# Second expert layer: tiles of 64 rows in two column groups past an expert's first 128 rows, and the second tile's gather ahead of the first's

### What does this kernel compute?

```python
def _moe2_ref(x, w_skip, w_gate, w1, w2):          # N, D, E, F = 1536, 512, 8, 1024
    do_compute = x @ w_skip > 0
    out = x.copy()
    xc = x[do_compute]
    logits = xc @ w_gate
    e_idx = np.argmax(logits, axis=1)
    ...                                            # probs = softmax(logits)
    gate_w = probs[np.arange(len(xc)), e_idx]
    for e in range(E):
        mask = e_idx == e
        h = np.maximum(xc[mask] @ w1[e], 0.0)
        y[mask] = gate_w[mask, None] * (h @ w2[e])
    out[do_compute] = xc + y
    return out
```

### What was edited?

Past an expert's first 128 records a tile has 64 (`Q`). Its records are loaded twice, to partitions 0 to 63 and 64 to 127. Its hidden product has 64 columns instead of 128. Its output rows are computed in two column groups of TensorE: the first 256 output columns on partitions 0 to 63, the others on 64 to 127; two additions on VectorE follow instead of one, and the store has 64 rows. The table of tiles counts in steps of 64, for up to 30 tiles instead of 19. The records and the gather of tile 1 are issued ahead of those of tile 0.

```diff
+Q = P // 2
+NX2 = (N - P) // Q
+NT2 = E + NX2
...
-    c[:, C_STEP:C_STEP + 12] = P * np.arange(12)
-    c[:, C_STEP] = 1e9
+    c[:, C_STEP:C_STEP + NX2] = P + Q * np.arange(NX2)
...
+        if ahead == 2:
+            first(1)
         first(0)
-        if ahead == 2:
-            first(1)
         step(0)
...
         def gather(t):
-            gp.wait_ge(s_rl[t], 16)
+            gp.wait_ge(s_rl[t], 16 if t < E else 32)
+            if t == 1:
+                gp.wait_ge(K["s_f"], K["use"][("xt", E - 2, 1)] + 1)
             if t == 0:
                 gp.wait_ge(s_t, 1)
...
-            gp.indirect_dma_start(io["out"], bass.IndirectOffsetOnAxis(ap=recs[:, t, 1:2], axis=0),
-                                  ob[:, t % 2, :], None, bounds_check=N - 1, oob_is_err=False
+            n = P if t < E else Q
+            gp.indirect_dma_start(io["out"], bass.IndirectOffsetOnAxis(ap=recs[0:n, t, 1:2], axis=0),
+                                  ob[0:n, t % 2, :], None, bounds_check=N - 1, oob_is_err=False
...
         def first(t):
-            if t == 0:
+            if t == 1:
                 sp.wait_ge(K["s_rsl"], 16 * 2)
...
+            for r in HALVES:
+                sp.dma_start(recs[r, t, :], K["rec_d"][bass.ds(at, Q), :]).then_inc(s_rl[t], 16)
...
+            n = P if t < E else Q
             for k in range(KD):
-                ins = nc.tensor.transpose(psT[:, 0, k * P:(k + 1) * P], xg[:, t % NR, k * P:(k + 1) * P],
-                                          cst[:, C_ID:C_ID + P])
+                ins = nc.tensor.transpose(psT[:, 0, k * n:(k + 1) * n], xg[0:n, t % NR, k * P:(k + 1) * P],
+                                          cst[0:n, C_ID:C_ID + n])
...
-                        ins = nc.tensor.matmul(psH[q][:, f * P:(f + 1) * P],
+                        ins = nc.tensor.matmul(psH[q][:, f * n:(f + 1) * n],
                                                w1[:, k2 % 2, k, (4 * q + f) * P:(4 * q + f + 1) * P],
-                                               xT[:, t % 2, k, :], start=k == 0, stop=k == KD - 1)
+                                               xT[:, t % 2, k, 0:n], start=k == 0, stop=k == KD - 1)
...
+                for r, c in zip(HALVES, COLS):
+                    ins = nc.tensor.matmul(psY[t % 2][r, 0:DM // 2], hh[:, t % 2, f, 0:Q], w2[:, k2 % 2, f, c],
+                                           start=f == 0, stop=f == KF - 1)
...
+            for r, c in zip(HALVES, COLS):
+                ins = nc.vector.scalar_tensor_tensor(out=ob[0:Q, t % 2, c], in0=psY[t % 2][r, 0:DM // 2],
+                                                     scalar=recs[r, t, 2:3].bitcast(F32), in1=xg[r, t % NR, c],
+                                                     op0=ALU.mult, op1=ALU.add)
```

More of the change, by code:

```diff
@@ L36 @@
 C_FIRST = C_UP
-C_STEP, C_LT, C_END = 394, 406, 470
-NT2 = N // P + E - 1
+Q = P // 2
+NX2 = (N - P) // Q
+NT2 = E + NX2
+C_STEP, C_LT = 394, 394 + NX2
+C_END = C_LT + E * E
 C_EN = C_END + NT2
@@ L1353, in regroup @@
     cnt = sb("cnt2", [1, E], F32)
-    cmp12 = sb("cmp12", [1, E, NJ], F32)
+    more = sb("more", [1, E, NX2], F32)
     tiles = sb("tiles", [1, E], F32)
@@ L1429, in table @@
         link(dve, nc.vector.tensor_copy(cnt[:, :], psN[0:1, 0:E]))
-        link(dve, nc.vector.tensor_tensor(cmp12[:, :, :], cnt[:, :].unsqueeze(2).to_broadcast([1, E, NJ]),
-                                          cst[0:1, C_STEP:C_STEP + NJ].unsqueeze(1).to_broadcast([1, E, NJ]), ALU.is_gt))
-        link(dve, nc.vector.tensor_reduce(tiles[:, :], cmp12[:, :, :], AX.X, ALU.add))
+        link(dve, nc.vector.tensor_tensor(more[:, :, :], cnt[:, :].unsqueeze(2).to_broadcast([1, E, NX2]),
+                                          cst[0:1, C_STEP:C_STEP + NX2].unsqueeze(1).to_broadcast([1, E, NX2]), ALU.is_gt))
+        link(dve, nc.vector.tensor_reduce(tiles[:, :], more[:, :, :], AX.X, ALU.add))
         link(dve, nc.vector.tensor_tensor(lt[:, :, :], tiles[:, :].unsqueeze(1).to_broadcast([1, E, E]),
@@ L1445, in table @@
                                           ALU.subtract))
-        link(dve, nc.vector.scalar_tensor_tensor(out=tab[:, NT2:2 * NT2], in0=tab[:, 0:NT2], scalar=float(NJ),
+        link(dve, nc.vector.scalar_tensor_tensor(out=tab[:, NT2:2 * NT2], in0=tab[:, 0:NT2], scalar=float(N // Q),
                                                  in1=tab[:, NT2:2 * NT2], op0=ALU.mult, op1=ALU.add))
-        link(dve, nc.vector.tensor_scalar(tab[:, NT2:2 * NT2], tab[:, NT2:2 * NT2], float(P), float(P), ALU.mult,
+        link(dve, nc.vector.tensor_scalar(tab[:, NT2:2 * NT2], tab[:, NT2:2 * NT2], float(Q), float(P), ALU.mult,
                                           ALU.add))
@@ L1508, in experts2 @@
     NR = 4
+    HALVES, COLS = (slice(0, Q), slice(Q, P)), (slice(0, DM // 2), slice(DM // 2, DM))
     s_rl = [sem(f"record_loaded{t}") for t in range(NT2)]
@@ L1563, in step @@
                     rest(t)
-        first(0)
         if ahead == 2:
             first(1)
+        first(0)
         step(0)
@@ L1643, in first @@
                 sp.wait_ge(K["s_tab"], 1)
-            at = t * N if t < E else sp.value_load(tabi[0:1, NT2 + t - E:NT2 + t - E + 1], min_val=0, max_val=E * N - P)
-            sp.dma_start(recs[:, t, :], K["rec_d"][bass.ds(at, P), :]).then_inc(s_rl[t], 16)
+            if t < E:
+                sp.dma_start(recs[:, t, :], K["rec_d"][t * N:t * N + P, :]).then_inc(s_rl[t], 16)
+                return
+            at = sp.value_load(tabi[0:1, NT2 + t - E:NT2 + t - E + 1], min_val=0, max_val=E * N - Q)
+            for r in HALVES:
+                sp.dma_start(recs[r, t, :], K["rec_d"][bass.ds(at, Q), :]).then_inc(s_rl[t], 16)
         def body(t):
@@ L1664, in transposes @@
                 pe.wait_ge(s_tc, t)
+            n = P if t < E else Q
             for k in range(KD):
-                ins = nc.tensor.transpose(psT[:, 0, k * P:(k + 1) * P], xg[:, t % NR, k * P:(k + 1) * P],
-                                          cst[:, C_ID:C_ID + P])
+                ins = nc.tensor.transpose(psT[:, 0, k * n:(k + 1) * n], xg[0:n, t % NR, k * P:(k + 1) * P],
+                                          cst[0:n, C_ID:C_ID + n])
             ins.then_inc(s_t, 1)
         def hidden(t):
-            k2 = E + t
+            k2, n = E + t, P if t < E else Q
             pe.wait_ge(s_w1[k2 % 2], 16 * (k2 // 2 + 1))
@@ L1692, in rows @@
                     pe.wait_ge(s_hr, 2 * t + f // 4 + 1)
-                ins = nc.tensor.matmul(psY[t % 2][:, :], hh[:, t % 2, f, :], w2[:, k2 % 2, f, :],
-                                       start=f == 0, stop=f == KF - 1)
+                if t < E:
+                    ins = nc.tensor.matmul(psY[t % 2][:, :], hh[:, t % 2, f, :], w2[:, k2 % 2, f, :],
+                                           start=f == 0, stop=f == KF - 1)
+                    continue
+                for r, c in zip(HALVES, COLS):
+                    ins = nc.tensor.matmul(psY[t % 2][r, 0:DM // 2], hh[:, t % 2, f, 0:Q], w2[:, k2 % 2, f, c],
+                                           start=f == 0, stop=f == KF - 1)
             if last == KF:
@@ L1722, in copy @@
             act.wait_ge(s_t, t + 1)
-            nc.scalar.copy(xT[:, t % 2, :, :], psT[:, 0, :].rearrange("p (k n) -> p k n", k=KD)).then_inc(s_tc, 1)
+            n = P if t < E else Q
+            nc.scalar.copy(xT[:, t % 2, :, 0:n], psT[:, 0, 0:KD * n].rearrange("p (k n) -> p k n", k=KD)).then_inc(s_tc, 1)
         def relu(t):
             for q in range(2):
+                n = P if t < E else Q
                 act.wait_ge(s_h, 2 * t + q + 1)
-                nc.scalar.activation(hh[:, t % 2, 4 * q:4 * q + 4, :],
-                                     psH[q][:, :].rearrange("p (f n) -> p f n", f=4), ACT.Relu).then_inc(s_hr, 1)
+                nc.scalar.activation(hh[:, t % 2, 4 * q:4 * q + 4, 0:n],
+                                     psH[q][:, 0:4 * n].rearrange("p (f n) -> p f n", f=4), ACT.Relu).then_inc(s_hr, 1)
         tiles(act, copy, nothing, before=relu)
@@ L1739, in add @@
                 dve.wait_ge(s_st[t % 2], 16 * (t // 2))
-            nc.vector.scalar_tensor_tensor(out=ob[:, t % 2, :], in0=psY[t % 2][:, :],
-                                           scalar=recs[:, t, 2:3].bitcast(F32), in1=xg[:, t % NR, :],
-                                           op0=ALU.mult, op1=ALU.add).then_inc(s_o, 1)
+            if t < E:
+                nc.vector.scalar_tensor_tensor(out=ob[:, t % 2, :], in0=psY[t % 2][:, :],
+                                               scalar=recs[:, t, 2:3].bitcast(F32), in1=xg[:, t % NR, :],
+                                               op0=ALU.mult, op1=ALU.add).then_inc(s_o, 1)
+                return
+            for r, c in zip(HALVES, COLS):
+                ins = nc.vector.scalar_tensor_tensor(out=ob[0:Q, t % 2, c], in0=psY[t % 2][r, 0:DM // 2],
+                                                     scalar=recs[r, t, 2:3].bitcast(F32), in1=xg[r, t % NR, c],
```

(2 more changed lines are left out.)

### Where does the old version spend its time?

One profiled execution on the slowest core, in us unless ns is written; L12 is line 12 of the kernel. 1 busy time (PEld: TensorE's weight loads), 2 busy tenths in 40 slices (PEclk: granted clock), 3 DMA queues, 4 the chain that ended last, 5 costly groups with the idle time before them and its releaser, 6 DMA issues.

```text
span 667.6 us, 11473 instructions
## 1 busy us (share of the span) xinstructions
PE 638.4 (96%) x4400; PEld 501.5 (75%) x4400; DVE 361.9 (54%) x1117; ACT 292.0 (44%) x549; POOL 153.4 (23%) x149
## 2 busy tenths in 40 slices
PE   7999999999999999798999999999959889999996
PEld 4777677677777665387898898989959857767774
DVE  6877767677777768778786867863302220000000
ACT  5867676766776767233352534431111101111110
POOL 5440303132225704101010110102321123322110
PEclk9999999999999999989999999999969989999999
DMA  8975645455563100635372544538973669999940
GB/s 205 232 170 127 160 119 125 118 120 143 160 174 86 32 2 11 236 126 170 109 266 93 194 151 150 181 121 270 375 250 93 225 204 339 355 339 343 354 149 17
DMA packets 73757, 118.45 MB, mean 177 GB/s; under 512 B 33400, under 2 KB 36600, under 8 KB 73426
## 3 DMA queue, kind: packets, MB, share of 16 engines
q1 hardware_dynamic: 69298, 108.72, 53.4%
q0 software_dynamic: 4080, 8.93, 3.8%
q10 hardware_dynamic: 320, 0.01, 0.0%
HBM read 88.13 MB, written 12.36 MB: 151 GB/s over the span
## 4 chain that ended last, share of the span: by engine, by line
PE 86%; DVE 5%; DMA 3%; issue 2%; another core or an unknown queue 2%; ACT 1%; POOL 1%; SPq 0%; POOLq 0%; DVEq 0%
PE psB L1020 13%; PE psB L1034 11%; PE psB L320 9%; PE psB L305 9%; PE psB L1693 9%; PE psB L1679 9%; PE psA L290 6%; PE psA L292 5%; PE psB L1058 2%; PE psB L335 2%; PE psA L956 2%; PE psB L267 2%; PE psB L259 1%; DMA xg<-x_scratch,recs 1%
## 5 line engine op out<-in xcount | busy, mean ns | idle before, releaser
L440 DVE TENSOR_REDUCE mx<-psA 128x1 f32<-128x768 f32 x96 | 91.8, 957 | 45.7 <-PE psA L292 44.1
L508 ACT ACTIVATE prob<-psA,ebi,esc 128x768 f32<-128x768 f32 x96 | 95.8, 998 | 28.8 <-DVE ebi L386 28.8
L1020 PE MATMUL psB<-xgT,w 128*128 128x192 f32 x512 | 94.3, 338 | 0.3 <-ACT xgT L1103 0.3
L1020 PEld LDWEIGHTS psB<-xgT,w 128*128 128x128 f32 x512 | 86.1, 197 | 6.0 <-issue 5.6
L1034 PE MATMUL psB<-hT,w 128*128 128x192 f32 x512 | 88.2, 329 | 0.0
L1034 PEld LDWEIGHTS psB<-hT,w 128*128 128x128 f32 x512 | 82.7, 190 | 0.3
L305 PE MATMUL psB<-cst,prob 128*128 128x128 f32 x576 | 78.7, 273 | 0.3
L290 PE MATMUL psA<-kH,qT 128*128 128x384 f32 x192 | 74.3, 387 | 2.8 <-ACT kB L547 1.6
L559 ACT COPY pT<-psB 128x512 f32<-128x512 f32 x96 | 56.5, 589 | 40.5 <-PE psB L305 39.5
L305 PEld LDWEIGHTS psB<-cst,prob 128*128 128x128 f32 x576 | 67.6, 140 | 6.0 <-DVE pT L453 1.9
L1740 DVE SCALAR_TENSOR_TENSOR ob<-psB,recs,xg 128x512 f32<-128x512 f32 x9 | 6.8, 751 | 117.2 <-PE psB L1693 117.2
(11 more groups left out here) (263 smaller groups left out, 886.8 us busy)
## 6 DMA issues: line engine op xcount, KB each, us to landing
w<-in_moe_w SPq DMA_DIRECT2D x34, 2048.0 KB
kH<-hi SPq DMA_DIRECT2D x30, 192.0 KB, 3.5
q_in<-in_q SPq DMA_DIRECT2D x16, 192.0 KB, 3.7
k_in<-in_k SPq DMA_DIRECT2D x16, 192.0 KB, 4.1
v_in<-in_v SPq DMA_DIRECT2D x8, 384.0 KB, 3.4
x_scratch<-x_of_batch SPq DMA_DIRECT2D x2, 1536.0 KB, 7.0
x_scratch<-x SPq DMA_DIRECT2D x8, 384.0 KB, 8.3
qT<-hi SPq DMA_DIRECT2D x15, 192.0 KB, 3.5
```

Source lines behind the costliest of these rows:

```text
L440: nc.vector.tensor_reduce(mx[:, u:u + 1], psS[u % 2][:, :, 0:HALF], AX.XY, ALU.max).then_inc(s_dv, 1)
L508: nc.scalar.activation(prob[:, u % 2, :, :], psS[u % 2][:, :, 0:HALF], ACT.Exp, bias=ebi[:, u:u + 1], scale=esc[:, u:u + 1], accum_out=den ...
L1020: ins = nc.tensor.matmul(ps[:, (f % 2) * CAP:(f % 2 + 1) * CAP], w1[:, k % 2, d, f * P:(f + 1) * P], xgT[:, k % 2, d, :], start=d == 0, st ...
```

### How long did it take before?

| | us |
|---|---|
| median of 3 runs | 666.3 |
| profiled execution, its own time | 669.37 |
| span of the profiled execution | 667.6 |
| TensorE matmul busy | 638.4 (96%) |
| VectorE busy | 361.9 (54%) |
| ScalarE busy | 292.0 (44%) |
| GpSimd busy | 153.4 (23%) |
| second layer's tiles, first hidden matmul to end of span | 527.9 to 667.6 |

### What happened to the run time?

Faster: a run takes 0.82% less time than it did.

| | before | after |
|---|---|---|
| median, runs of the first comparison | 666.7 us (4 runs) | 661.0 us (4 runs, 660.47 to 663.0) |
| ratio, 95% interval | | 0.9918 [0.9892, 0.9944] |
| profiled execution, its own time | 669.37 us | 663.0 us |
| span of the profiled execution | 667.6 us | 661.2 us |

What follows compares the result with a forecast made beforehand. The prediction took TensorE as the limit where the change acts, in the second layer. From 666.3 us it took 3.4 for the output rows and 3.6 for the earlier gather, giving 659.3 us, range 657.3 to 662.8.

Steps and rivals of the forecast that it cites:

- One further tile of 64 rows is enough: Second layer, the one expert over 128: under 64 rows left, so again one further tile, now of 64 rows.
- The output rows halve, minus 3.4 us: Last tile's output rows: half as many columns in two column groups side by side, 6.88 us becomes about 3.45.
- The hidden product gains nothing from half the columns: Last tile's hidden product, 7.14 us before: no gain expected from half the columns, as the weight load sets the pace.
- The gather in time, minus 3.6 us: Second tile's start: 2.4 us wait nearly vanishes, row matmuls gain another 1.6; up to 4.2 with transposes, 3.6 counted.
- The additions cost 0.1 us and a smaller store gives it back: Kernel's end: two half-width VectorE additions instead of one cost about 0.1 us, a smaller store gives about that back.
- The strongest way to slower: Last tile: short matmuls let TensorE's clock fall to half over 10.6 us, time about 670 us; chance of slower 0.04.

### Why was the prediction right, and where a term of it was off?

The change made the kernel faster by 5.7 us in the first comparison (666.7 to 661.0 us) and by 7.0 us in a second one with more runs (668.05 to 661.02 us, ratio 0.9897). The prediction said 7.0 us less, 659.3 us from a start of 666.3, in a range of 657.3 to 662.8. That its sum and the second comparison both come to 7.0 is in part luck, as its terms were off in both directions: the gather's 3.6 us was 4.28, the output rows' 3.4 was 3.25, and 0.17 us at the end and 0.14 ahead of the last tile were lost where it counted nothing.

**The main cause is two separate savings on TensorE, which limits the second layer.** The earlier gather of the second tile took 4.3 us out of the stretch from the first tile's hidden product to the second's (19.08 us before, 14.80 after). Two column groups took 3.25 us out of the last tile's output rows (6.88 to 3.63 us). Each was shown alone: with only the order of the records and gathers changed the kernel took 663.8 us against 667.3, with only the smaller tile 663.7 us against 667.3.

**One further tile of 64 rows is enough.** The prediction read this from 0.10 MB written by the last store, some 49 rows. The trace after shows one such tile. Had the expert had more than 64 rows left, a second tile would have added some 11 us of TensorE work (an estimate: 7.09 us for its hidden product and 3.63 for its output rows).

**The output rows halve, minus 3.4 us.** Measured: minus 3.25. The estimate took from the attention's pairs of column groups (68.0 us for 360 instructions of 384 columns) that two groups run side by side. Its reading was generous: 0.19 us for one of them is more than the 0.16 us that 192 columns take at the pace of four matmuls of 512 columns in 1.72 us, so that source gave a factor of 1.7 and not 2. With the same 64 rows in one column group the rows took 7.03 us, so fewer rows alone save nothing: the time goes by the columns that stream through, and the second group is what shares them. The Trainium skill, "TensorE: Matmul & The Clock Gate", section "Part 3: Packing small matmuls — row/col tiling", says that the array can be addressed in tiles when K or M is under 128, and that several matmuls then run in it concurrently. This case's trace agrees, with a factor of 7.03/3.63 = 1.94 for two groups.

**The hidden product gains nothing from half the columns.** Measured: 7.09 us for 64 matmuls of 64 columns against 7.14 us for 128 columns (the profile shows two matmuls and two loads for each of the program's 32 calls). The prediction got this from eight matmuls of 9 columns with 96-column weights, which took 0.108 us each. The pace fits the weight loads, which number 64 for either width; that they set it, and not some other cost of each matmul, was not tried by itself. The Trainium skill, "TensorE: Matmul & The Clock Gate", section "LDWEIGHTS (loading the stationary operand)", gives a load's time in ns as its columns divided by 1.2, an estimate of 107 ns for 128 columns. The trace agrees: it has 7.09/64 = 111 ns for each load and matmul.

**The gather in time, minus 3.6 us.** The mechanism was right and the term too small by 0.3 to 0.7 us: the order was worth 4.3 us against the profiled kernel before, and 3.9 us against a profiled execution of the old order with the smaller tile, where the wait was 1.97 us. The wait of 2.4 us vanished whole, the row matmuls behind it went from 3.29 to 1.72 us, and the transposes from 0.77 to 0.44; the prediction had named up to 4.2 us in all and counted 3.6 without saying why. It named three things that would help the gather: an earlier slot, a place before the 2 MB weight load, and no other gather ahead. The last was not needed. With the load held back and the old order kept, the first tile's gather still ahead, the gather took 3.6 us instead of 7.04 and the wait was gone. How much the earlier slot and the place before the load give apart was not tried. Beside the load the gathers moved 0.26 MB in 3.7 us, without it 0.64 MB. The Trainium skill, "DMA: Bandwidth & Descriptors", section "Queues, rings and completion order", says that each DMA engine goes round-robin between the queues it has work for, a packet at a time. The trace agrees in so far as both queues moved data in that stretch, and the gathers were slowed.

**The additions cost 0.1 us and a smaller store gives it back.** This step missed. The two additions of 64x256 took 0.98 us against 0.75 for one of 128x512, and the smaller store's issue took 0.92 us against 0.98. The tail from the start of the addition to the end became 0.17 us longer (5.39 to 5.56 us).

**The clock did not fall over the last tile.** The strongest way to slower was that short matmuls would bring the slow clock, for 10.6 us more. The granted clock was 1.00 from 640 to 656 us.

**Why the first comparison fell short of the trace's sum, and why 659.3 us was too low.** The layer's own stretches gave 4.13 + 3.31 - 0.17 = 7.3 us, the first four runs 5.7 and the second comparison 7.0. The changed kernel took 661.0 us in both; the kernel before took 666.7 and 668.05, and 667.29 in a third set of 25 runs that went from 664.64 to 669.71. So the prediction's 659.3 was 1.7 us too low chiefly because its start of 666.3 us, a median of 3 runs, was itself some 1 us low against those 25. A smaller table, with room for 19 tiles instead of 30, gave 660.95 us, so neither table nor program length took the difference.

The scatter arises ahead of the second layer, and the traces show where. Two executions of the identical changed kernel began the first tile's hidden product at 528.78 and 526.30 us. Of these 2.5 us, 1.7 arose between 283 and 302 us: behind a wait of 1.5 us for gathered rows, which both had, the granted clock from 285 to 290 us was 0.67 in one and 1.00 in the other. The profiled kernel before (527.91 us) had this slow stretch too, with 0.77, so it does not enter the comparison of the two traces. The 0.87 us between them are other things: 0.31 us stood at 307 us already, and 0.42 came at 315 us, where TensorE waited 0.48 us for gathered rows only in the kernel after.

What decides whether the clock falls at 285 us stays open. It fell in four of the eight traces, in all three with 128-row further tiles and in one of the five with 64-row ones. With so few traces that may be chance. If it is not, a part of the gain in the medians, up to 1.7 us, would come from there, although the second layer's own 7.3 us already make up the whole of it.

### What carries over to other kernels?

When few rows are left for an expert, a smaller tile paid here only where fewer columns streamed through in all, and not where 64 weight loads stayed 64: 64 columns instead of 128 gained 0.05 us of 7.14, while two column groups took the output rows from 6.88 to 3.63 us. A small gather that TensorE waits for should be issued ahead of a large load, or the load held back until it has landed: here either removed the same 4.3 us, and of these only 2.4 us appeared as a wait, the rest as slower matmuls behind it. Where a sum by stretches and a handful of runs differ by a microsecond, compare the start of the changed stretch in both traces, and the granted clock ahead of it, before looking for a cause in the change.

### What did the runs show of the hardware that was not expected?

- A gather of 128 rows of 2 KB took 3.6 us from issue to landing with only other gathers beside it, and 7.04 us beside a 2 MB load issued 0.5 us ahead of it as well.
- Behind the same wait of 1.5 us TensorE's granted clock fell to 0.67 from 285 to 290 us in one execution of the changed kernel and stayed at 1.00 in another, 1.7 us apart in time by 302 us.
- VectorE took 482 ns for an addition of 64x256 and 744 ns for one of 64x512, against 751 ns for 128x512: fewer partitions save nothing, and half the columns save about a third.
- A matmul with 64 weight columns and 512 streaming columns took as long as one with 128 (7.03 and 6.88 us for 16).
